# Attention of the fused kernel: five TensorE runs per pair of heads in place of seven, reciprocals turned in the first run, transfer queue reordered

### Which function is being tuned?

```python
def _attn_ref(q, k, v):                 # 4 x 8 heads, 576 positions, 64 features
    scores = scale * np.matmul(q, k.transpose(0, 1, 3, 2))
    mask = block_i >= block_j           # blocks of 64 positions
    scores = np.where(mask, scores, -1000000000.0)
    scores = scores - np.max(scores, axis=-1, keepdims=True)
    attn = np.exp(scores)
    attn = attn / (np.sum(attn, axis=-1, keepdims=True) + 1e-09)
    return np.matmul(attn, v)

x = _attn_ref(q, k, v)    # then heads side by side: 4 x 576 x 512
x = _moe_ref(x, ...)      # mixing with the previous position, squared relu, sigmoid gate
x = _moe2_ref(x, ...)     # a token mixer and a channel mixer
```

### Which lines change?

TensorE's list for a pair becomes: turns of THREES, FOURS and INVERSE, scores of six chunks, turns of SEVENS, SIXES, SMALL and EIGHTS, scores of three chunks, weighing. A group is four blocks filling a PSUM bank, from one or two chunks or three, but for INVERSE, which is the block of chunk 8 with the reciprocals and is turned ninth of 25. Scores of chunks 0, 1 and 2 share the bank of the front output. The chunks' maxima and exponentials get matching orders, VectorE copies two groups per pair in place of three, and ScalarE five as before. In the transfer queue the values are loaded one pair ahead in place of two, the weights come in single pieces, and the keys last. The first pair has orders of its own; ScalarE's and GpSimd's part of the next layer comes one pair later, the last after the loop. Left out below are the renamed counters of the semaphores.

```diff
-GROUPS = ((0, 1), (2, 3), (5,), (4,), (8,), (8,), (7,), (6,))
-IN_BACK_BANK, WITH_INVERSES = 4, 5
-GROUP_OF = (0, 0, 1, 1, 3, 2, 7, 6, 5)
-BY_ACT, BY_DVE = (0, 1, 2, 5, 7), (3, 4, 6)
+FIRST_SCORES, SCORES = (3, 0, 1, 2, 4, 5, 6, 8, 7), (3, 4, 0, 1, 5, 2, 6, 8, 7)
+FIRST_MAXIMA, MAXIMA = (3, 0, 1, 2, 4, 5, 8, 6, 7), (3, 4, 5, 0, 1, 2, 8, 6, 7)
+FIRST_EXPS, EXPS = (3, 2, 0, 1, 4, 5, 6, 8, 7), (3, 4, 5, 2, 0, 1, 6, 8, 7)
+SCORE_BANK = (6, 6, 6, 0, 1, 2, 0, 1, 2)
+SCORE_AT = (0, BLOCK, 3 * BLOCK, 0, 0, 0, 0, 0, 0)
+SWAPPED = (1, 1, 1, 1, 0, 0, 0, 1, 1, 0)
+
+
+GROUPS = (((3, 0), (3, 1), (5, 1), (5, 2)), ((4, 0), (4, 1), (4, 2), (5, 0)), ((8, 4),),
+          tuple((7, b) for b in range(4)), tuple((6, b) for b in range(4)),
+          ((0, 0), (1, 0), (2, 0), (2, 1)), tuple((8, b) for b in range(4)))
+TURNED_BANK = (4, 3, 5, 5, 4, 1, 7)
+THREES, FOURS, INVERSE, SEVENS, SIXES, SMALL, EIGHTS = range(7)
+FRONT = (THREES, FOURS, SMALL)
+GROUP_OF = (SMALL, SMALL, SMALL, THREES, FOURS, FOURS, SIXES, SEVENS, EIGHTS)
+BY_ACT, BY_DVE = (THREES, FOURS, INVERSE, SIXES, SEVENS), (SMALL, EIGHTS)
...
+            if g == SMALL:
+                return bank, PT[:, 0:4 * P]
+            if g == FOURS:
+                return bank, PT[:, 8 * P:12 * P]
+            if g == THREES:
+                return (bank.rearrange("p (b x) -> p b x", b=2),
+                        PT[:, 5 * P:19 * P].rearrange("p (b x) -> p b x", b=2)[:, :, 0:2 * P])
+            if g == INVERSE:
                 return bank[:, 0:P], PT[:, 26 * P:27 * P]
-            j = GROUPS[g][0]
-            first, by = (j, 4) if j < 6 else (8 + j, 3)
-            n = 3 if j < 6 else 4
-            place = PT[:, P * first:P * (first + by * n)].rearrange("p (b x) -> p b x", b=n)[:, :, 0:P]
-            return bank[:, 0:P * n].rearrange("p (b q) -> p b q", b=n), place
+            first = 8 + GROUPS[g][0][0]
+            return (bank.rearrange("p (b q) -> p b q", b=4),
+                    PT[:, P * first:P * (first + 12)].rearrange("p (b q) -> p b q", b=4)[:, :, 0:P])
...
             values(0, 0)
             queries(1, 0)
+            queries(1, 1)
             keys(1, 0)
-            values(0, 1)
-            queries(1, 1)
-            sp.dma_start(MU[:, 0, :], mu_k.rearrange("(c p) -> p c", p=P), allow_slow_non_contiguous=True).then_inc(mu_in, 16)
-            sp.dma_start(MU[:, 1, :], mu_r.rearrange("(c p) -> p c", p=P), allow_slow_non_contiguous=True).then_inc(mu_in, 16)
-            weights(0)
             for n in range(PAIRS):
                 inverses_out(*divmod(n, 2))
                 inverses_in(*divmod(n, 2))
+                if n + 1 < PAIRS:
+                    values(*divmod(n + 1, 2))
+                if n + 4 < PAIRS:
+                    queries(*divmod(n + 4, 2))
+                for i in (0, 1) if n == 0 else (n + 1,) if n < PAIRS - 1 else ():
+                    weights(i)
                 if n + 3 < PAIRS:
                     keys(*divmod(n + 3, 2))
-                if n + 4 < PAIRS:
-                    queries(*divmod(n + 4, 2))
-                if n + 2 < PAIRS:
-                    values(*divmod(n + 2, 2))
-                if n % 2 and n < PAIRS - 4 or n == PAIRS - 4:
-                    weights((n + 2) // 2)
+                if n == 0:
+                    sp.dma_start(MU[:, 0, :], mu_k.rearrange("(c p) -> p c", p=P), allow_slow_non_contiguous=True).then_inc(mu_in, 16)
+                    sp.dma_start(MU[:, 1, :], mu_r.rearrange("(c p) -> p c", p=P), allow_slow_non_contiguous=True).then_inc(mu_in, 16)
...
+                if j in (3, 4, 5) and pair:
+                    pe.wait_ge(exp_done, raised(*prior, {3: 6, 4: 7, 5: 8}[j]) + E_FREE)
+                elif j == 0 and pair > 1:
+                    pe.wait_ge(x_front_done, pair * 3 - 3 + XF_FREE)
+                elif j == 6:
+                    pe.wait_ge(exp_done, raised(it, s, 3) + E_FREE)
+                elif j == 8:
+                    pe.wait_ge(exp_done, raised(it, s, 5) + E_FREE)
+                    if pair:
+                        pe.wait_ge(pt_act, kept_by_act(*prior, FOURS))
+                elif j == 7:
+                    pe.wait_ge(exp_done, raised(it, s, 4) + E_FREE)
+                    if pair:
+                        pe.wait_ge(pt_dve, kept_by_dve(*prior, SMALL))
+                w, bank, at0 = width(j), SCORE_BANK[j], SCORE_AT[j]
...
                 pair = it * 2 + s
-                pe.wait_ge(exp_done, count(it, s, GROUPS[g][-1]) + 1 + E_FREE)
-                if g == WITH_INVERSES:
+                prior = divmod(pair - 1, 2)
+                if g == THREES:
+                    pe.wait_ge(exp_done, raised(it, s, 5 if pair else 8) + E_FREE)
+                    if pair:
+                        pe.wait_ge(pt_act, kept_by_act(*prior, SIXES))
+                elif g == FOURS:
+                    pe.wait_ge(exp_done, raised(it, s, 8) + E_FREE)
+                elif g == INVERSE:
                     pe.wait_ge(rinv_done, pair + 1)
+                    if pair:
+                        pe.wait_ge(pt_act, kept_by_act(*prior, SEVENS))
+                elif g == SEVENS:
+                    pe.wait_ge(exp_done, raised(it, s, 7) + E_FREE)
+                    pe.wait_ge(pt_act, kept_by_act(it, s, INVERSE))
+                elif g == SIXES:
+                    pe.wait_ge(pt_act, kept_by_act(it, s, THREES))
+                elif g == SMALL:
                     if pair < PAIRS - 1:
-                        pe.wait_ge(exp_done, count(*ahead(it, s, 1), 2) + 1 + E_FREE)
-                elif g == IN_BACK_BANK:
+                        pe.wait_ge(exp_done, raised(*ahead(it, s, 1), 4) + E_FREE)
+                else:
                     pe.wait_ge(x_back_done, pair + XB_FREE)
...
+                if pair < PAIRS - 1:
+                    pe.wait_ge(exp_done, raised(*ahead(it, s, 1), 1) + E_FREE)
+                pe.wait_ge(pt_act, kept_by_act(it, s, FOURS))
+                pe.wait_ge(pt_dve, kept_by_dve(it, s, SMALL))
+                for b, first, step, n, at0 in ((0, 0, 1, 2, 0), (0, 2, 3, 4, P), (1, 3, 3, 4, P), (2, 10, 3, 2, 2 * P)):
+                    turned = PT[:, P * first:P * (first + step * n)].rearrange("p (j h q) -> p j h q", h=2 * step, q=BLOCK)
                     for h in range(2):
-                        last = nc.tensor.matmul(PS[DH * h:DH * h + DH, 6, P * b:3 * P], VB[:, s, b, DH * h:DH * h + DH],
-                                                turned[:, :, h, :], start=b == 0, stop=b == 2)
+                        last = nc.tensor.matmul(PS[DH * h:DH * h + DH, 6, at0:at0 + BLOCK * n], VB[:, s, b, DH * h:DH * h + DH],
+                                                turned[:, :, h, :], start=b == 0, stop=n == 2)
...
-                for gs, js in (((0, 1), (0, 1, 2, 3)), ((2, 3, 4), (4, 5)), ((5, 6, 7), (6, 7, 8))):
-                    for g in gs:
-                        turn(it, s, g)
-                    for j in js if more else ():
-                        scores(*ahead(it, s, 1), j)
+                for g in (THREES, FOURS, INVERSE):
+                    turn(it, s, g)
+                for j in SCORES[0:6] if more else ():
+                    scores(*ahead(it, s, 1), j)
+                for g in (SEVENS, SIXES, SMALL, EIGHTS):
+                    turn(it, s, g)
+                for j in SCORES[6:9] if more else ():
+                    scores(*ahead(it, s, 1), j)
                 weigh_front(it, s)
...
             def step(it, s, before, more, chunk):
                 inverse_sums(it, s)
-                for j in range(NB):
-                    if more:
-                        maximum(*ahead(it, s, 1), j)
-                    if j == 1 and before:
-                        keep_back(*before)
-                    if j == 2 and before:
-                        keep_front(*before)
-                    if j == 3:
-                        keep_turned(it, s, 3)
-                    if j == 5:
-                        keep_turned(it, s, 4)
-                        keep_turned(it, s, 6)
+                if before:
+                    keep_front(*before)
+                for j in (3, 4) if more else ():
+                    maximum(*ahead(it, s, 1), j)
+                if before:
+                    keep_back(*before)
+                for j in (5, 0, 1, 2) if more else ():
+                    maximum(*ahead(it, s, 1), j)
+                for g in BY_DVE:
+                    keep_turned(it, s, g)
+                for j in (8, 6) if more else ():
+                    maximum(*ahead(it, s, 1), j)
                 if chunk is not None:
                     mix(0, [chunk])
+                if more:
+                    maximum(*ahead(it, s, 1), 7)
...
-                keep_turned(it, s, 0)
-                keep_turned(it, s, 1)
-                for js, g in (((0, 1, 2), 2), ((3,), 5), ((4, 5), 7), ((6, 7, 8), None)):
-                    for j in js if more else ():
-                        exponentials(*ahead(it, s, 1), j)
-                    if g is not None:
```

(119 more changed lines are left out.)

45 lines of the change are left out of this document (11 added, 34 removed).

### What did one profiled run look like?

How to read it: one execution, slowest core, us unless ns; L and a number is a source line. 1 busy time by engine, 2 the same in 40 slices (tenths; PEclk the granted TensorE clock), 3 DMA queues, 4 the chain that set the end, 5 groups by cost and what they waited for, 6 DMA issues and landing times.

```text
span 766.7 us, 12726 instructions
## 1 busy us (share of the span) xinstructions
PE 759.0 (99%) x4650; PEld 630.2 (82%) x4650; DVE 333.2 (43%) x656; ACT 242.4 (32%) x616; POOL 208.8 (27%) x170
## 2 busy tenths in 40 slices
PE   8999999999999999999999999999999999999998
PEld 4666666698989889898989999888888888888898
DVE  5677788845545464554573314221230221222030
ACT  6777788833232323232205222200210120020020
POOL 1344455633434343444450197000000000000000
PEclk9999999999999999999999999999999999999999
DMA  7566666330000000000044000000000100100010
GB/s 230 194 194 194 207 197 195 127 110 0 1 0 0 0 0 0 0 0 0 0 164 165 1 0 2 0 1 27 27 0 0 55 0 0 55 0 0 0 56 29
DMA packets 26740, 42.78 MB, mean 56 GB/s; under 512 B 3664, under 2 KB 15952, under 8 KB 26192
## 3 DMA queue, kind: packets, MB, share of 16 engines
q1 hardware_dynamic: 26704, 42.29, 16.8%
HBM read 37.49 MB, written 4.79 MB: 55 GB/s over the span
## 4 chain that ended last, share of the span: by engine, by line
PE 95%; DMA 3%; SPq 0%; DVE 0%; issue 0%; ACT 0%; DVEq 0%; ACTq 0%
PE PS L400 78%; PE PS L460 6%; PE PS L428 6%; PE PS L475 2%; PE PS L490 2%; DMA SPREAD<-inverse 2%; DMA inverse<-PT 1%; PE PS L591 1%; DMA QR<-in_qT 1%; PE PS L594 0%; SPq L323 0%; DVE XU L722 0%; ACT PT L932 0%; DVE NMAX L675 0%; SPq L334 0%
## 5 line engine op out<-in xcount | busy, mean ns | idle before, releaser
L1026 ACT ACTIVATE HH<-PS 128x512 fp32r<-128x512 f32 (+1 forms) x60 | 33.3, 555 | 245.1 <-PE PS L400 245.1
L400 PE MATMUL PS<-UL,C_HI 128*128 128x512 f32 (+1 forms) x240 | 88.3, 368 | 0.0
L400 PE MATMUL PS<-UH,C_HI 128*128 128x512 f32 (+1 forms) x240 | 88.3, 368 | 0.0
L400 PE MATMUL PS<-UH,C_LO 128*128 128x512 f32 (+1 forms) x240 | 88.3, 368 | 0.0
L400 PE MATMUL PS<-HH,C_HI 128*128 128x512 f32 (+1 forms) x240 | 88.3, 368 | 0.0
L400 PE MATMUL PS<-HH,C_LO 128*128 128x512 f32 (+1 forms) x240 | 88.3, 368 | 0.0
L922 ACT ACTIVATE PR<-PS,NMAX 128x64 f32<-128x64 f32 (+2 forms) x144 | 74.9, 526 | 18.5 <-DVE NMAX L675 17.5
L884 DVE SCALAR_TENSOR_TENSOR HL_FRONT<-PS,HH 128x512 fp32r<-128x512 f32 (+1 forms) x50 | 31.9, 638 | 96.6 <-ACT HH L1026 96.6
L400 PE MATMUL PS<-HL_FRONT,C_HI 128*128 128x512 f32 (+1 forms) x200 | 73.6, 368 | 0.0
L675 DVE TENSOR_REDUCE NMAX<-PS 128x1 f32<-128x64 f32 (+2 forms) x144 | 64.3, 484 | 19.2 <-PE PS L428 18.6
L1036 POOL TENSOR_TENSOR XL<-RB,XH 128x384 fp32r<-128x384 f32 x48 | 51.0, 1080 | 73.0 <-ACT XH L943 73.0
(11 more groups left out here) (104 smaller groups left out, 1418.3 us busy)
## 6 DMA issues: line engine op xcount, KB each, us to landing
KR<-in_kT SPq DMA_DIRECT2D x15, 576.0 KB, 4.8
C_RAW<-in_w_c SPq DMA_DIRECT2D x2, 3072.0 KB, 10.7
QR<-in_qT SPq DMA_DIRECT2D x15, 320.0 KB, 4.9
SPREAD<-inverse SPq DMA_DIRECT2D x32, 144.0 KB, 3.0
VB<-in_v SPq DMA_DIRECT2D x16, 256.0 KB, 4.0
out<-XU SPq DMA_DIRECT2D x4, 1024.0 KB, 3.9
WKR_RAW<-in_w_kr SPq DMA_DIRECT2D x8, 384.0 KB, 4.3
WV_RAW<-in_w_v SPq DMA_DIRECT2D x8, 256.0 KB, 4.8
```

Of the source, the lines that this page charges most:

```text
L400: last = nc.tensor.matmul(o, a, b, start=start and i == 0, stop=stop and i == n - 1)
L1026: nc.scalar.activation(HH[:, f, 0:width], PS[:, f % 3, 0:width], ACT.Relu).then_inc(h_hi, 1)
```

### How long did it take before?

| what | value |
|---|---|
| median of three executions | 768.67 us |
| the profiled execution: its own time | 768.58 us |
| its span | 766.7 us |
| TensorE matmul, busy in the span | 759.0 us (99%) |
| VectorE, ScalarE, GpSimd, busy in the span | 333.2, 242.4, 208.8 us |
| granted TensorE clock | full in all 40 slices |
| VectorE busy in 80 to 100 and 100 to 120 us | 16.12 and 16.97 us |
| ScalarE busy in the same | 15.98 and 16.49 us |
| VectorE per pair: front product, its edge, back product | 0.55, 0.15, 0.36 us |
| VectorE: two copies of 128x512 | 1.28 us |
| ScalarE: exponentials of chunks 6, 7, 8 | 0.63, 0.68, 0.74 us |
| end of the last exponential (122.89 + 0.21) to end of the reciprocals (123.38 + 0.22) | 0.50 us |

### Did it help?

The kernel now needs 1.1% more time.

The changed kernel takes 777.12 us (median of four executions, 776.34 to 777.99) against 768.60 us for the kernel before: a ratio of 1.0113 with a 95% interval of 1.0096 to 1.0131. It is 8.5 us slower. The profiled execution took 776.34 us, its span is 774.5 us.

A forecast was written before the change was run, and what follows sets the result against it. TensorE was taken to bound the attention stage. Seven pairs times 0.38 us (2.7 us), the stall 1.0 us and the second half 0 to 1 us made 3.7 us less: 765.0 us, range 761.8 to 769.5 us.

The forecast's parts named there:

- the two runs fewer: TensorE, attention: removing one run of transposes and one of scores saves at most 0.35 to 0.4 us per pair.
- a stall of 1.0 us: Pair 1: the 0.95 us that transposes waited for VectorE's product with SPREAD should go, as the inverses' transfer finishes sooner.
- the new loop: VectorE and ScalarE between two reciprocals: about 8.6 us, under TensorE's 8.8; from the ninth pair about 9.1, no gain.
- the way back: TensorE's switch from scores back to transposes, taken as 0.2 us by estimate.
- the spare time found there: First pair: spare time there before covers about the wait for its reciprocals before any score of the second.
- The way to the other side: VectorE-ScalarE loop 0.2 to 0.3 us longer per pair through semaphore latency: 771 us; slower by over 0.2% given 0.15.

### Why was the prediction wrong?

It forecast 765.0 us (761.8 to 769.5) and the kernel took 777.12 us. It expected the two runs fewer to save 0.38 us in each of seven pairs and a stall of 1.0 us to go, and the new loop, from one pair's reciprocals to the next, to stay just short enough. (A run is a stretch of transposes or of scores on TensorE; a step is the time from one pair's first transpose to the next pair's; the mix is VectorE's side work for the next layer, two instructions that write RA and RB; SPREAD holds the reciprocals that come back through DRAM.)

**The main cause.** From the ninth pair on, VectorE's mix for the next layer stands ahead of the maximum of chunk 7, and so in the chain maximum of chunk 7, exponential, reciprocals, TensorE's first run, which the change had just closed. TensorE waited up to 2.2 us there, and these pairs (the last left out) took 68.96 us against 64.50 us: 4.5 us of the 7.8 us between the two profiled executions. With the mix moved behind chunk 7 they took 65.57 us in the profiled execution; with GpSimd's weight pieces split later 66.73 us. The step of the prediction that failed is its loop from one pair's reciprocals to the next, put at 8.6 us and for these pairs at 9.1 us: it added ScalarE's cast of 0.51 us and put the mix itself, 1.1 us of VectorE in the same chain, at nothing. The place of the mix cost 0.4 us per pair (9.43 against 9.01 to 9.05 us), and GpSimd, which now splits a piece of weights in every pair and not two in every second, stretched three of the first seven mixes by 0.3 to 1.9 us.

**The two runs saved.** The prediction took 0.35 to 0.4 us per pair and summed with 0.38 (its own two terms, 0.13 for a run of transposes and 0.2 for the way back, make 0.33). A step with no wait took 8.82 us against 9.16 us: 0.34 us. This part was right, and none of it reached the kernel's time, because other waits took its place.

**The loop before the ninth pair.** It was put at 8.6 us, just under TensorE's 8.8, and the step was 9.20 us, so the 2.7 us forecast for the saved runs were not seen at all (55.53 against 55.57 us for six pairs). The sum took VectorE as busy throughout (its eight maxima of 0.447 us make 3.6 us, not 3.5). In the trace VectorE stands idle for TensorE inside that loop, 0.22, 0.24 and 0.44 us in the pair from 52 us on. The last of these comes of the order: VectorE takes chunk 8's maximum ahead of chunk 6's, while ScalarE wants chunk 6 first, and chunk 8's scores are complete only 1.5 us after the run began. ScalarE stands idle for 1.0 us in every pair before it starts the last three exponentials. With the order exchanged TensorE's wait for the reciprocals was gone in these pairs and the first steps were 8.92 to 9.03 us. What then stood between them and 8.82 us is not settled: the second run of transposes and the second run of scores took up to 0.1 us longer each, with no wait named.

**The first pair.** That the spare time found there would cover the wait for the reciprocals was wrong. Its first transposes now wait for the eighth of its nine exponentials and start at 14.07 us, not at 11.05 us: 3.0 us. Of that, the next two pairs give back 0.7 us, as the 0.95 us stall at SPREAD in pair 1 is gone, which was forecast rightly. They would give back more, but TensorE had stood for 2.14 us and its granted clock fell to half. Three kernels with the same wait and no fall of the clock took 18.3 us for these two steps and this one 19.67 us, so 1.4 us are the clock's.

**The last pair** stands in no term of the prediction. With no scores left to work on, TensorE waits for the reciprocals (0.39 us), for ScalarE's copy of their block (0.45 us) and for VectorE's copy (0.44 us): 7.50 us in place of 6.37.

**The way to the other side**, which the prediction named as its strongest rival, was in the right place: a loop of VectorE and ScalarE so long that the first half gains nothing and each pair of the second takes 9.4 us. The undisturbed steps were 9.43 us. That number was luck, for its reason was latency at the hand-overs, where the runs show the place of the mix. The stretched mixes, the first pair and the last stand in no part of it, and its 771 us was 6 us short.

**The transfer queue** was not weighed at all. With the old queue and the old list of splits put back the kernel took 773.91 us, 3.2 us less. In the profiled executions that gain is 2.3 us in pairs 8 to 14, where the splits no longer meet the mix, and 1.4 us of clock at the start, less 1.3 us lost in pairs 2 to 7. The clock seems part of it in the other executions too: their mean granted clock was 0.996 to 0.998 in all four of the changed kernel and 1.0 in four of the five with the old queue.

**What stays open.** With the maximum of chunk 6 taken first and the mix behind chunk 7 the kernel took 773.22 us, still 0.6% above the one before: TensorE's wait for the reciprocals was down from 5.5 to 1.1 us, and its wait behind the front product, and so for SPREAD, was up from 0.7 to 5.2 us. These orders and the old queue were not tried together. Turning the reciprocals late alone made the kernel no faster (779.24 us): VectorE's front product had been moved to the head of its list, where it waited up to 2.8 us for SPREAD. That a kernel of five runs can beat the one before was not shown by any run.

### What carries over to other kernels?

Moving a value's use ahead on the busiest engine can make every instruction that stands before that value, on every engine, part of the loop: add up the loop again with all of them, side work too, and in the order in which each list has them, and with the busiest engine's own outputs that they wait for. A spare 1 us in an engine's idle time is spare only where that work was; the same work in another place met GpSimd and the critical chain at once. And give the first and the last repetition sums of their own: here they were 3.4 of the 7.8 us. When such a loop is shortened, name the wait that stands behind it: here it was SPREAD, and it took back most of what two better orders gave.

### What did the runs show of the hardware?

A VectorE instruction beside one of GpSimd can take over twice its time. The two halves of the mix show it: RB, with two inputs in SBUF, took 0.62 us alone and 1.49 us beside GpSimd's QS; RA, with one tensor input in SBUF, took 0.41 to 0.50 us alone and 1.51 us beside GpSimd's WKR_LO. With GpSimd's weight pieces moved away both were at their short time up to pair 14. The Trainium skill says in "SBUF — State Buffer", section "Who interferes with whom", that GpSimd has VectorE's second pair of SBUF ports, that a VectorE instruction with two SBUF inputs contends with a GpSimd instruction that reads SBUF, and that for one in a 2-port mode whoever issues first gets the ports for the whole instruction and the other blocks. The traces agree in that RA and RB, which started second, end 0.2 and 0.4 us behind GpSimd's instruction.

The TensorE clock, by 2 us windows of the changed kernel at its start (window, length, TensorE busy and count, granted clock, DMA share, GB/s):

```profile
12.00:14.00 2.00, 0.00 (x0) 1.00 0.51 142
14.00:16.00 2.00, 1.93 (x13) 0.60 0.41 166
16.00:18.00 2.00, 2.00 (x24) 0.55 0.05 11
18.00:20.00 2.00, 2.00 (x20) 1.00 0.27 98
```

After 2.1 us without a matmul the clock went to its lower level (1.2 of 2.4 GHz) while TensorE was busy again; the two middle windows lack 0.40 and 0.45 of full speed, 1.7 us in all. With the same wait of 2.14 us it did not fall in the profiled executions of three other kernels, and it didn't with a wait of 0.99 us. It fell with the reciprocals turned late too, at the start after 2.14 us and once more after a wait of 2.60 us (granted 0.50 in the 2 us from 86 us on).

How soon a small transfer lands varied with what had been issued ahead of it in its queue. In the changed kernel the read of SPREAD, which waits for the write of the inverses to land, was issued 3.6 to 4.7 us after that write where keys (576 KB) had been issued 0.9 to 1.4 us ahead of it, 4.4 and 3.1 us after it where they were 1.8 and 1.9 us ahead, and 1.3 to 3.2 us after it where they were 3.5 to 4.8 us ahead. The distance to the keys is not all of it: with the old queue, where queries, values and weights are issued between the keys and the next write, the read came 2.5 to 4.7 us after the write though the keys were 3.3 to 5.8 us ahead. The Trainium skill, "DMA: Bandwidth & Descriptors", section "Two DMAs through the same engine are not ordered", says that descriptors of one queue of one DMA engine start in order; these figures don't contradict it.
